# The low halves of split weights made by VectorE instead of GpSimd, and the plan of a second pass moved into the first

### Which function is being tuned?

```python
def _moe_ref(x, w_gate, w1, w2):                 # N, D, E, F = 9984, 256, 8, 1024
    cap = N // E
    logits = x @ w_gate
    order = np.argsort(-logits.flatten())
    for idx in order:
        tok, e = (int(idx) // E, int(idx) % E)
        if assigned[tok] >= 0 or counts[e] >= cap:
            continue
        assigned[tok] = e
        counts[e] += 1
    for e in range(E):
        mask = assigned == e
        h = np.maximum(x[mask] @ w1[e], 0.0)
        out[mask] = h @ w2[e]
...
def _moe2_ref(x, expert_emb, tau, w1, w2):
    logits = xn @ en.T / tau                     # rows of x and of expert_emb, normalised
    expert_idx = np.argmax(logits, axis=1)
    for e in range(E):
        mask = expert_idx == e
        h = np.maximum(x[mask] @ w1[e], 0.0)
        out[mask] = gate_w[mask, None] * (h @ w2[e])
```

### Which lines change?

VectorE makes the low parts in one instruction from the staging buffer (multiply by the scale, subtract the high part), so ScalarE makes the high part in one instruction as well, and the intermediate buffers go. In the greedy assignment the 32 chunks are cut into 64 halves of 512 columns, and up to 13 of them are placed in each of the last five phases: one behind each comparison, the rest ahead of the wait for the totals. These five phases are written out instead of looped. The transposed weights have one buffer of their own, loaded from GpSimd's queue, and one expert's product stands behind each phase and one behind the last. In pass one VectorE makes one whole low chunk in each refill body. The plan, the blank rows and the last 5 chunks now stand at the end of pass one, in the same block.

```diff
             weights.split_loads(sp, 0)
-            weights.turned_loads(sp, ins["moe_w2_turned"])
...
-            weights.split_low(pool, 0)
+            weights.turned_loads(pool, ins["moe_w2_turned"])
             weights.gate_low(pool)
...
+            def phase_and_gate(i):
+                phase(i)
+                weights.gate_products(pe, i, gate_w, psq)
             with pe.Fori(0, SCALED_AFTER) as i:
-                phase(i)
+                phase_and_gate(i)
             pe.wait_ge(weights.scanned, weights.scans)
             nc.tensor.matmul(pss[:, :, :], ones_p[:, :], weights.sums[:, :, :], start=True, stop=True).then_inc(summed, 1)
-            with pe.Fori(SCALED_AFTER, GATED_AFTER) as i:
-                phase(i)
-            with pe.Fori(GATED_AFTER, E - 1) as i:
-                phase(i)
-                for s in range(2):
-                    weights.gate_products(pe, 2 * (i - GATED_AFTER) + s, s, gate_w, psq)
+            with pe.Fori(SCALED_AFTER, E - 1) as i:
+                phase_and_gate(i)
+            weights.gate_products(pe, E - 1, gate_w, psq)
...
+            def split(h):
+                weights.low(dve, 0, h // 8, h // 2 % 4, h % 2)
+            def phase(i, halves=()):
                 step.restart()
+                halves = iter(halves)
...
                                            ALU.subtract, ALU.is_ge).then_inc(compared, 1)
+                    for h in islice(halves, 1):
+                        split(h)
                     dve.wait_ge(crossed, i * CROSSES + (r + 1))
...
+                for h in halves:
+                    split(h)
                 dve.wait_ge(total, i + 1)
...
-            with dve.Fori(SCALED_AFTER, E - 1) as i:
-                phase(i)
+            PER_PHASE = -(-8 * E // (E - 1 - SCALED_AFTER))
+            for n in range(E - 1 - SCALED_AFTER):
+                phase(SCALED_AFTER + n, range(PER_PHASE * n, min(PER_PHASE * (n + 1), 8 * E)))
+            dve.wait_ge(weights.low_done, 8 * E)
...
-    def turned_loads(self, sp, turned):
+        return self.scans + 2 * E * round_
+    def turned_loads(self, eng, turned):
 
         for e in range(E):
-            if e < 2:
-                sp.wait_ge(self.stage_scaled, 2 * 2 * E)
-            else:
-                sp.wait_ge(self.gate_made, e - 1)
-            n = self.scans + 2 * E + e
-            sp.dma_start(self.stage[n % 2][:, :].rearrange("p (k f) -> p k f", k=2),
-                         turned[e].rearrange("(k p) f -> p k f", p=P)).then_inc(self.stage_in[n % 2], 16)
-    def gate_products(self, pe, e, s, gate_w, out):
-        pe.wait_ge(self.stage_in[s], 16 * ((self.scans + 2 * E) // 2 + e // 2 + 1))
+            if e:
+                eng.wait_ge(self.gate_made, e)
+            eng.dma_start(self.turned[:, :].rearrange("p (k f) -> p k f", k=2),
+                          turned[e].rearrange("(k p) f -> p k f", p=P)).then_inc(self.turned_in, 16)
+    def gate_products(self, pe, e, gate_w, out):
+        pe.wait_ge(self.turned_in, 16 * e + 16)
...
-            elif m >= 2:
-                sp.wait_ge(self.stage_scaled, 2 * (2 * E * round_ + m - 1))
+            else:
+                sp.wait_ge(self.low_done, 4 * (2 * E * round_ + m - 1))
             self.load(sp, self.before(round_) + m, round_, m)
 
     def high(self, act, round_, e, k):
 
+        act.wait_ge(self.stage_in[k // 2], 16 * (self.before(round_) // 2 + e + 1))
+        self.nc.scalar.activation(self.place(e, k, 0), self.staged(k), ACT.Copy, scale=self.factor(round_, k // 2)).then_inc(self.high_done, 1)
+    def staged(self, k):
+        return self.stage[k // 2][:, k % 2 * F:(k % 2 + 1) * F].rearrange("p (k d) -> p k d", d=D)
+    def low(self, dve, round_, e, k, h=None):
         c = 2 * 2 * E * round_ + 4 * e + k
-        act.wait_ge(self.stage_in[k // 2], 16 * (self.before(round_) // 2 + e + 1))
-        if not isinstance(c, int) or c >= 2:
-            act.wait_ge(self.low_done, c - 1)
-        self.nc.scalar.activation(self.scaled[k % 2][:, :], self.stage[k // 2][:, k % 2 * F:(k % 2 + 1) * F], ACT.Copy,
-                                  scale=self.factor(round_, k // 2)).then_inc(self.stage_scaled, 1)
-        act.wait_ge(self.stage_scaled, c + 1)
-        self.nc.scalar.copy(self.place(e, k, 0), self.scaled[k % 2][:, :].rearrange("p (k d) -> p k d", d=D)).then_inc(self.high_done, 1)
-    def low(self, pool, round_, e, k):
-        c = 2 * 2 * E * round_ + 4 * e + k
-        pool.wait_ge(self.high_done, c + 1)
-        self.nc.gpsimd.tensor_tensor(self.place(e, k, 1), self.scaled[k % 2][:, :].rearrange("p (k d) -> p k d", d=D), self.place(e, k, 0),
-                                     ALU.subtract).then_inc(self.low_done, 1)
+        dve.wait_ge(self.high_done, c + 1)
+        js = slice(0, F // D) if h is None else slice(h * F // D // 2, (h + 1) * F // D // 2)
+        self.nc.vector.scalar_tensor_tensor(self.place(e, k, 1)[:, js, :], self.staged(k)[:, js, :], self.factor(round_, k // 2),
+                                            self.place(e, k, 0)[:, js, :], ALU.mult, ALU.subtract).then_inc(self.low_done, 2 if h is None else 1)
...
-                weights.split_loads(sp, 1, 0, REFILLED // 2 + 2)
+                weights.split_loads(sp, 1)
+                plan.blank_pages(sp)
...
-                if chunk:
-                    weights.low(pool, 1, *chunk)
...
             pipelined(act, body)
+            if sort:
+                act.wait_ge(down_done, Q * NT)
+                weights.split_high(act, 1, REFILLED)
...
+                if chunk:
+                    weights.low(dve, 1, *chunk)
...
             pipelined(dve, body)
+            if sort:
+                plan.pairs(dve)
+                weights.split_low(dve, 1, REFILLED)
...
+    def blank_pages(self, sp):
+        sp.wait_ge(self.blank, 1)
+        sp.wait_ge(self.counted, 1)
+        ends_at = [sp.alloc_register(f"plan_end{k}") for k in range(2)]
+        for e in range(E):
+            sp.reg_load(ends_at[e % 2], self.last[0:1, e:e + 1])
+            at = sp.snap(ends_at[e % 2], min_val=e * ARENA, max_val=e * ARENA + N)
+            sp.dma_start(self.pages[bass.ds(at, PAIR), :].rearrange("(q p) w -> p q w", p=P),
+                         self.nothing[:, 0:ROW].rearrange("p (o w) -> p o w", o=1).broadcast_to([P, 2, ROW])).then_inc(self.padded, 16)
+        sp.wait_ge(self.padded, 16 * E)
...
+        V.tensor_copy(self.last[:, :], run).then_inc(self.counted, 1)
+        V.memset(self.nothing[:, 0:ROW], 0.0).then_inc(self.blank, 1)
+        dve.wait_ge(self.blank, 1)
+        zero = self.nothing[0:1, 0:E]
+        step(V.tensor_tensor(n_e[:, :], run, base, ALU.subtract))
+        step(V.tensor_scalar(ti[:, :], n_e[:, :], float(PAIR - 1), None, ALU.add))
...
         experts_pass(nc, "one", y, x2, weights, 0, T1 // 2, idx1, T1 // E // 2, ident16, route, room)
-        plan_second(nc, route, ins, weights, x2)
         experts_pass(nc, "two", x2, out, weights, 1, PAIRS2, None, None, ident16, route)
```

More of the change, by code:

```diff
@@ L3 @@
 from contextlib import ExitStack
+from itertools import islice
 import numpy as np
@@ L587, in greedy_owner @@
         SCALED_AFTER = 2
-        GATED_AFTER = E - 1 - E // 2
         @block.sync
@@ L686, in best_open @@
                 step(V.tensor_scalar(pick[:, :], pick[:, :], -1.0, None, ALU.add))
-            def phase(i):
+            def split(h):
+                weights.low(dve, 0, h // 8, h // 2 % 4, h % 2)
+            def phase(i, halves=()):
                 step.restart()
+                halves = iter(halves)
                 def cross(r, k, n):
@@ L918, in __init__ @@
         self.stage = [sb(f"stage{s}", [P, 2 * F]) for s in range(2)]
-        self.scaled = [sb(f"scaled{s}", [P, F]) for s in range(2)]
+        self.turned = sb("turned", [P, 2 * F])
         self.sums, self.norm = sb("square_sums", [P, 4, E]), sb("norm", [P, 4])
@@ L924, in __init__ @@
         self.scanned, self.high_done, self.low_done = sem("scanned"), sem("weight_high"), sem("weight_low")
-        self.stage_scaled, self.scales_ok = sem("stage_scaled"), sem("scales_ok")
+        self.scales_ok, self.turned_in = sem("scales_ok"), sem("turned_in")
         self.gate_made, self.gate_scaled = sem("gate_made"), sem("gate_scaled")
@@ L967, in before @@
     def before(self, round_):
-        return self.scans + (2 * E + E) * round_
-    def turned_loads(self, sp, turned):
+        return self.scans + 2 * E * round_
+    def turned_loads(self, eng, turned):
         for e in range(E):
-            if e < 2:
-                sp.wait_ge(self.stage_scaled, 2 * 2 * E)
-            else:
-                sp.wait_ge(self.gate_made, e - 1)
-            n = self.scans + 2 * E + e
-            sp.dma_start(self.stage[n % 2][:, :].rearrange("p (k f) -> p k f", k=2),
-                         turned[e].rearrange("(k p) f -> p k f", p=P)).then_inc(self.stage_in[n % 2], 16)
-    def gate_products(self, pe, e, s, gate_w, out):
```

(89 more changed lines are left out.)

### What did one profiled run look like?

The page is one execution under the profiler, slowest core; times in us unless marked ns, Lnnn a source line. Parts: engine busy times, 40 slices in busy tenths (PEclk is TensorE's granted clock), DMA queues, the critical chain, the costliest instruction groups (busy, mean ns, idle before and its releaser), DMA issues. The chain is left out here.

```text
span 1933.7 us, 36215 instructions
## 1 busy us (share of the span) xinstructions
PE 1417.5 (73%) x11222; PEld 1155.7 (60%) x11223; DVE 1061.3 (55%) x2736; ACT 712.5 (37%) x1025; POOL 473.2 (24%) x461
## 2 busy tenths in 40 slices
PE   1659969532122555456999999999079999999997
PEld 0223347321011444455888888888069999899896
DVE  0124313356766666675666666666256666565663
ACT  0111112155780000001555676667244444444442
POOL 1000000000590000002344566775412222222222
PEclk8779989655555555556999999999589999999999
DMA  9755557488660111002111132222411111111110
GB/s 178 232 196 190 182 168 251 135 284 279 222 209 23 44 43 43 0 3 70 34 50 44 64 100 97 90 92 74 116 46 49 51 49 50 44 45 48 47 44 4
DMA packets 91718, 192.86 MB, mean 100 GB/s; under 512 B 10469, under 2 KB 59642, under 8 KB 89844
## 3 DMA queue, kind: packets, MB, share of 16 engines
q1 hardware_dynamic: 78532, 155.37, 25.3%
q0 software_dynamic: 13120, 36.61, 6.3%
HBM read 138.02 MB, written 56.28 MB: 100 GB/s over the span
## 5 line engine op out<-in xcount | busy, mean ns | idle before, releaser
L1356 PE MATMUL two_psy<-down_high,two_hT 128*128 x1472 | 360.1, 273 | 1.2 <-DVE two_hT L1496 1.2
L1339 PE MATMUL two_psh<-two_xT,up_high 128*128 128x256 f16 x1472 | 358.7, 273 | 0.9 <-DVE two_xT L1505 0.9
L1356 PE MATMUL one_psy<-down_high,one_hT 128*128 (+1 forms) x1280 | 317.3, 276 | 1.5 <-DVE one_hT L1496 1.4
L1339 PE MATMUL one_psh<-one_xT,up_high 128*128 128x256 f16 x1280 | 313.9, 274 | 0.8 <-DVE one_xT L1505 0.8
L623 PE MATMUL greedy_psx<-greedy_reached,greedy_best_open 128*88 128x77 bf16 (+1 forms) x672 | 67.5, 272 | 188.3 <-DVE greedy_reached L694 188.3
L1339 PE MATMUL two_psh<-two_xT,up_low 128*128 128x256 f16 x736 | 201.2, 273 | 0.0
L1356 PE MATMUL two_psy<-down_low,two_hT 128*128 x736 | 200.6, 273 | 0.0
L1034 POOL TENSOR_TENSOR up_low<-scaled,up_high 128x1024 f16<-128x1024 f32 (+1 forms) x32 | 69.4, 2168 | 527.5 <-ACT up_high L1029 527.3
L1356 PE MATMUL one_psy<-down_low,one_hT 128*128 (+1 forms) x640 | 176.6, 276 | 0.0
L1339 PE MATMUL one_psh<-one_xT,up_low 128*128 128x256 f16 x640 | 175.0, 273 | 0.0
L623 PEld LDWEIGHTS greedy_psx<-greedy_reached,greedy_best_open 128*88 128x88 bf16 x672 | 55.5, 186 | 195.9 <-DVE greedy_reached L694 195.9
(11 more groups left out here) (270 smaller groups left out, 2701.8 us busy)
## 6 DMA issues: line engine op xcount, KB each, us to landing
stage<-in_moe_w SPq DMA_DIRECT2D x64, 1024.0 KB, 5.5
two_xg<-x_scratch SPq DMA_DIRECT2D x46, 265.0 KB, 2.8
zr<-z_scratch SPq DMA_DIRECT2D x20, 512.0 KB, 3.8
u_scratch<-ut SPq DMA_DIRECT2D x20, 512.0 KB, 2.9
z_scratch<-zt SPq DMA_DIRECT2D x21, 480.0 KB
uc<-u_scratch SPq DMA_DIRECT2D x21, 480.0 KB
xt<-in_x SPq DMA_DIRECT2D x21, 468.0 KB
y_scratch<-yt SPq DMA_DIRECT2D x21, 468.0 KB
```

Source lines behind the costliest of these rows:

```text
L1339: last = nc.tensor.matmul(psh[:, j, :], weights.up[a][:, bass.ds(e, 1), k * F + j * P:k * F + (j + 1) * P].rearrange("p o f -> p (o f)"), ...
L1356: last = nc.tensor.matmul(psy[:, q, 0:W], hT[s][:, a, j, q * P:(q + 1) * P], weights.down[b][:, bass.ds(e, 1), j, 0:W], start=(j == 0 and ...
```

### How long did it take before?

| | before |
|---|---|
| median of 3 runs | 1938.34 us (1931.62 to 1941.99) |
| the profiled execution | 1935.54 us, span 1933.7 us |
| busy share PE, DVE, ACT, POOL | 73%, 55%, 37%, 24% |
| greedy assignment, first to last search for the best score | 379.2 to 814.6 us |
| last weight scanned; gate products' scaling starts (ScalarE) | 496.6 us; 824.4 us |
| TensorE in 1000 to 1050 us (pass one) and in 1250 to 1300 us (with refill) | 50.00 us; 49.35 us busy |
| last rows of pass one sent by GpSimd | 1374.5 us |
| plan between the passes, first instruction of VectorE | 1381.8 us |
| a staging load of 1 MB, median from issue to landing | 5.5 us |

### What was predicted before the run?

The end was taken as decided by greedy assignment (serial VectorE-TensorE exchange), TensorE-bound pass one, and the gap where TensorE stands still. Greedy -31 + 3 + 7 + 8 = -13, then -13 - 2 - 17 = -32 us: 1906 us, range 1888 to 1924.

### Did it help?

The kernel now needs 1.7% less time.

The changed kernel takes 1908.72 us (median of 4 runs, 1904.8 to 1910.7) against 1940.16 us before (4 runs): a ratio of 0.983, with a 95% interval of 0.981 to 0.986, or 31.4 us less. The profiled executions are 24.8 us apart in span (1933.7 and 1908.9 us), because the Fourier stages, which the change doesn't touch, took 6.0 us longer in the one of after. Five profiles of kernels with the same Fourier stages put their end between 361.8 and 371.0 us. So the stretches are compared one by one, each from its own start. The slot table gives each token its place in pass one; the slots of pass one are the rows to which its results are sent for pass two.

The account below looks back on a forecast made before the run.

Parts of the forecast that it names:

- the two large terms: Greedy assignment: 31 us saved by removing GpSimd's subtractions; between pass one and pass two: 17 us saved.
- the term of pass one: Pass one: GpSimd's 27 subtractions go, VectorE takes 27 of about 1.2 us and has room, so -2 us.
- the gap between the passes: Between pass one and two: last rows sent some 5 us sooner, other transfers start before the barrier's old place; -17 us.
- GpSimd's share in the greedy stretch: Greedy assignment: GpSimd's subtractions slow VectorE, losing 31 us; the change removes them all, so -31 us.
- The 64 halves: Greedy assignment: VectorE makes 64 halves of 512 columns, most fitting its 0.90 us idle per crossing; +3 us allowed.
- The turned weights loaded among the scans: Greedy stretch: two or three megabytes of turned weights come between the scans' DMA loads; +7 us.
- The last turned tile: Greedy stretch's end: it loads only after the product before it, so GpSimd's gate subtraction comes some 8 us later; +8 us.

### Why was the prediction right, and where a step of it was wrong?

The forecast was 1906 us, as -32 us; measured were 1908.7 us and -31.4 us. The mechanism of the two large terms was right; the term of pass one had the wrong sign, and smaller errors the other way made up for it. The main cause of the gain is that GpSimd no longer subtracts beside VectorE in the greedy assignment: the third phase fell from 88.4 to 56.5 us, and 32 subtractions of data that nobody uses, added to the changed kernel, brought it to 97.7 us and the kernel from 1908.7 to 1954.2 us, with less DMA traffic and less work on ScalarE than the kernel before had. The second cause is the gap between the passes, 17.5 us shorter. Phases here are those of the greedy assignment.

The Trainium skill says in "SBUF — State Buffer", section "Who interferes with whom", that a VectorE instruction with two inputs in SBUF contends with a GpSimd instruction that reads SBUF. Its section "Summary: rules for kernel authors" says that the second one to issue then fully blocks until the first finishes. The trace agrees: the comparison with two such inputs ended 0.66 us after GpSimd's subtraction, at 2.16 us in place of 0.86, while the masked product, whose first input is in PSUM, kept its 0.24 us.

- GpSimd's share in the greedy stretch: 31 us were read from the instructions that VectorE completes in windows with and without GpSimd (53 and 81 against 97 in 50 us). It was 31.9 us in the third phase, the new halves included. The four phases behind it, in which GpSimd subtracted in neither kernel, were 1.4 us shorter; that writing them out did this was not tried.
- The 64 halves, allowed 3 us: they cost nothing. A half takes 0.75 us and VectorE was idle for 0.90 us in a crossing; the comparison and the masked product start 1.76 us apart with and without it.
- The turned weights loaded among the scans, 7 us: it was 2.8 us, mis-sized; profiles of two more kernels with the same greedy part gave 3.7 and 5.3 us. The two phases and the scales took 119.9 against 119.8 us; the cost shows ahead of them, where VectorE waits 8.29 instead of 5.71 us for its constants while the first turned megabyte is under way. That this megabyte is the cause was read from the order of the loads and not tried.
- The last turned tile, 8 us: it was 6.3 us, with TensorE idle 5.85 us for the load.
- The gap between the passes, 17 us: it was 17.5 us (41.7 to 24.2). That GpSimd's last sends come some 5 us sooner holds (5.7 us), and with the plan put back in a block of its own behind a barrier the gap was 33.7 us, so 9.5 of the 17.5 us are the overlap with the end of pass one.
- Pass one, where the step fails: "It has room, so -2 us." It was +10.1 us. The step put the chunk that VectorE takes over at nothing. VectorE did have room by its share of busy time (67.46 us of 100 before, late in pass one), but the step did not ask what stands behind the chunk. The 1.28 us lay between the row factors and the rows' low parts, for which TensorE's transposes wait; each refill body (a pair of tiles, and one chunk of the next weights) took 11.9 us instead of the 11.1 of a body without refill. With the chunk moved ahead of the hidden layer's low half, where VectorE waits for ScalarE anyway, TensorE was busy 100.00 us of 100 and the kernel took 1888.1 us. The time of pass one was then 473.3 us, 5.2 us under that of the kernel before: the room was there, in another place. Twenty-two bodies in a row of this stretch took 249.8 us in the kernel before, 261.8 in the changed kernel and 244.1 with the chunk moved.

So the forecast was this near by luck, because the errors offset each other: GpSimd's share, the halves, the scans, the last tile and the gap came out 2.3 + 3 + 4.2 + 1.7 + 0.5 = 11.7 us better than their terms, pass one 12.1 us worse.

### What carries over to other kernels?

Count how many instructions an engine completes in a window with and without a neighbour, not only its busy share: a held instruction looks busy. Put moved work into a wait that the timeline shows, and not ahead of an instruction that others wait for; an average of idle time doesn't say whether the place is free. The same 1.28 us of VectorE's work cost 0.8 us a body of pass one in one place and nothing in another, a few instructions earlier.

### What did the runs show of the hardware that was not expected?

A held instruction on VectorE lasts until GpSimd's is through, so tiny ones lose most for their size: in phase 3 of the kernel before, operations on 88 columns that take 0.2 us alone took up to 2.12 us.

```profile
513.71 4.25 POOL L1034 TENSOR_TENSOR up_low<-scaled,up_high 128x1024 f16<-128x1024 f32 x2 [0.31 <-ACT up_high L1029]
513.77 2.12 DVE L723 TENSOR_SCALAR greedy_key<-greedy_half 128x88 f32<-128x88 int32 x1
```

This one has a single input tensor, so holding is not confined to two inputs. A reduction over 704 columns was not held: with the subtractions added to the changed kernel it took 1.85 us beside them, as it does alone.

Free of GpSimd, VectorE's multiply-and-subtract reads float32 and float16 and writes float16 at 0.75 us for 512 columns and 1.28 us for 1024, against 2.1 to 2.2 us for GpSimd's plain subtraction of 1024.
